# Adding the two value parts of attention heads 0 to 12 ahead of the back transposes

## What was changed

In heads 0 to 12 (`JOINED = 13`) the value bank of each half is still copied whole to `OS`, which now has three places. Two DMAs of 64 rows then move the low part's rows of the first half and the high part's rows of the second half to the other 64 partitions of `OC`. GpSimd adds there, 64 rows at a time, so that `OC` holds the sums of half 0 in rows 0 to 63 and of half 1 in rows 64 to 127. One `back` unit of three transposes replaces two, one copy by ScalarE replaces two, and GpSimd multiplies the whole head at once (`finish_joined`). The last three heads work as before. The back unit of head h stands in slot 5 of head h + 2 (slot 3 of head 14 for head 12). The inverse row sums are made in slot 3. The edge row's high copy on ScalarE moves from slot 0 to slot 5 of head 14, its low part on GpSimd from slot 3 of head 14 to slot 1 of head 15.

```diff
@@ -68,6 +68,9 @@
 SCALES = tuple(FIRST + 8 + 4 * i for i in range(4))
 
 
+JOINED = NH - 3
+
+
 def schedule():
 
 
@@ -79,10 +82,8 @@
             units.append(("bits", 1, 0))
         if h + 2 < NH and t == 4:
             units.append(("bits", h + 2, 0))
-        if 0 < h < NH - 2 and t == 3:
-            units.append(("back", h - 1, 0))
-        if 1 < h < NH - 1 and t == 1:
-            units.append(("back", h - 2, 1))
+        if 1 < h < NH - 1 and t == (3 if h == NH - 2 else 5):
+            units.append(("back", h - 2, 0))
         if h >= NH - 2 and t == 5:
             units.append(("back", h - 1, 0))
         if h == NH - 1 and t == 2:
@@ -138,10 +139,12 @@
     halfpi = put("halfpi", [P, 1])
     tail = used[0] + 4 * 2 * DM
     OL2 = put("OL2", [P, 2, HALF, P], F32, tail - 4 * 2 * DM)
-    OS2 = put("OS2", [P, HALF, D])
-    used[0] = tail
-    tail = used[0]
-    OS = put("OS", [P, 2, HC])
+    OC = OL2[:, 1].rearrange("p j d -> p (j d)")
+    OS = put("OS", [P, 3, HC])
+
+    def value_rows(h, c):
+        return OS[:, 2 if c else h % 2]
+
     un_at = used[0]
     UN = put("UN", [P, 2, DM])
     region = used[0]
@@ -351,6 +354,8 @@
                    "pv": sem("s_os"),
                    "back": sem("s_ol")}
         s_sum = sem("s_sum")
+        s_join = sem("s_join")
+        s_across = sem("s_across")
         s_x = sem("s_x")
         s_mr = sem("s_mr")
         s_bl = sem("s_bl")
@@ -559,6 +564,13 @@
                     sp.dma_start(QM[D:D + NM, b, c].bitcast(F32), MR[row:row + NM].bitcast(F32)).then_inc(s_mask, 16)
                     sp.dma_start(KM[D:D + NM, b, c].bitcast(F32), MR[row + NM:row + 2 * NM].bitcast(F32)).then_inc(s_mask, 16)
 
+            def move_across(h):
+                sp.wait_ge(emptied["pv"], 2 * (h + 1))
+                if h:
+                    sp.wait_ge(s_ring, done["back", h - 1, 0])
+                sp.dma_start(OC[D:P], value_rows(h, 1)[0:D]).then_inc(s_across, 16)
+                sp.dma_start(OC[0:D], value_rows(h, 0)[D:P]).then_inc(s_across, 16)
+
             load_qk(0)
             sp.dma_start(E[:, NE - 1, :], qk[NH]).then_inc(s_turned, 16)
             load_qk(1)
@@ -576,6 +588,8 @@
                 if h + 1 < NH:
                     load_v(h + 1)
                     move_bits(h + 1)
+                if 1 < h < JOINED + 2:
+                    move_across(h - 2)
             for n in [*range(EARLY), *range(AGAIN, NRAW), *range(EARLY, AGAIN), *range(NRAW, len(pieces))]:
                 kind, f = pieces[n]
                 if last_use[n] is not None:
@@ -637,17 +651,37 @@
                 pool.wait_ge(s_mask, 64 * (h - 1))
                 nc.gpsimd.tensor_scalar(MR[:], MB[0:MC], paired[:, 0:1], paired[:, 1:2], ALU.is_gt, ALU.mult).then_inc(s_mr, 1)
 
+            def join(h):
+                pool.wait_ge(s_across, 32 * (h + 1))
+                if h + 4 < NH:
+                    pool.wait_ge(s_top, 2 * (h + 4))
+                else:
+                    pool.wait_ge(s_mr, h + 2)
+                nc.gpsimd.tensor_tensor(OC[D:P], OC[D:P], value_rows(h, 1)[D:P], ALU.add).then_inc(s_join, 1)
+                pool.wait_ge(s_join, 2 * h + 1)
+                nc.gpsimd.tensor_tensor(OC[0:D], OC[0:D], value_rows(h, 0)[0:D], ALU.add).then_inc(s_join, 1)
+
+            def finish_joined(h):
+                st = slice(h * QT % NSTAT, h * QT % NSTAT + QT)
+                row = (h // H) * QT
+                pool.wait_ge(emptied["back"], h + 1)
+                pool.wait_ge(s_inv, 2 * (h + 1))
+                nc.gpsimd.tensor_tensor(X[:, row:row + QT, (h % H) * D:(h % H + 1) * D].rearrange("p (c j) d -> p j c d", c=2),
+                                        OL2[:, 0].rearrange("p j (c d) -> p j c d", c=2),
+                                        einv[:, st].rearrange("p (c j) -> p j c", c=2).unsqueeze(3).to_broadcast([P, HALF, 2, D]),
+                                        ALU.mult).then_inc(s_x, 2)
+
             def finish(h, i):
                 half = 2 * h + i
+                two = OL2[:, 1 - i]
                 st = slice((half * HALF) % NSTAT, (half * HALF) % NSTAT + HALF)
                 row = (h // H) * QT + i * HALF
-                pool.wait_ge(emptied["back"], half + 1)
-                if half:
-                    pool.wait_ge(s_x, half)
-                nc.gpsimd.tensor_tensor(OS2[:], OL2[:, i, :, 0:D], OL2[:, i, :, D:P], ALU.add).then_inc(s_sum, 1)
-                pool.wait_ge(s_sum, half + 1)
+                pool.wait_ge(emptied["back"], nth["back", h, i])
+                pool.wait_ge(s_x, half)
+                nc.gpsimd.tensor_tensor(two[:, :, 0:D], two[:, :, 0:D], two[:, :, D:P], ALU.add).then_inc(s_sum, 1)
+                pool.wait_ge(s_sum, half - 2 * JOINED + 1)
                 pool.wait_ge(s_inv, 2 * (h + 1))
-                nc.gpsimd.tensor_tensor(X[:, row:row + HALF, (h % H) * D:(h % H + 1) * D], OS2[:],
+                nc.gpsimd.tensor_tensor(X[:, row:row + HALF, (h % H) * D:(h % H + 1) * D], two[:, :, 0:D],
                                         einv[:, st].unsqueeze(2).to_broadcast([P, HALF, D]), ALU.mult).then_inc(s_x, 1)
 
             def split_v(h):
@@ -731,7 +765,7 @@
 
             def first_edge_low():
                 pool.wait_ge(s_xh, 1)
-                pool.wait_ge(s_even, 2)
+                pool.wait_ge(s_el, 1)
                 nc.gpsimd.tensor_tensor(XHL[LOW:LOW + 1, 0:LH + 1], FX[:, 0:LH + 1], XHL[0:1, 0:LH + 1].bitcast(F32),
                                         ALU.subtract).then_inc(s_xl, 1)
                 pool.wait_ge(s_xl, 1)
@@ -784,9 +818,12 @@
                     split_top(h + 2)
                 if (h, t) == (NH - 1, 0):
                     finish(NH - 3, 0)
-                if slot and t == 2:
-                    if h > 1 and h != NH - 1:
-                        finish(h - 2, 1)
+                if slot and t == 1 and 1 < h < JOINED + 2:
+                    join(h - 2)
+                if (h, t) == (NH - 2, 4):
+                    finish_joined(h - 2)
+                if (h, t) == (NH, 2):
+                    finish(NH - 2, 1)
                 if (h, t) == (NH - 1, 3):
                     finish(NH - 3, 1)
                 if (h, t) == (NH, 1):
@@ -797,10 +834,12 @@
                     even_part()
                     odd_part()
                     even_low_part()
-                if slot and t == 3 and h and h not in (NH - 2, NH - 1):
-                    finish(h - 1, 0)
+                if (h, t) == (NH, 3):
+                    finish(NH - 1, 0)
                 if slot and t == 4 and h + 1 < NH:
                     split_v(h + 1)
+                if slot and t == 5 and 1 < h < NH - 2:
+                    finish_joined(h - 2)
                 if (h, t) in ((9, 5), (10, 5), (11, 5)):
                     fold_part(h - 9, False)
                 if (h, t) in ((12, 5), (13, 5), (14, 1)):
@@ -809,13 +848,12 @@
                     fold_first_edge()
                 if (h, t) == (14, 2):
                     fold_even()
-                if (h, t) == (14, 3):
-                    first_edge_low()
                 if (h, t) == (14, 5):
                     fold_odd()
                 if (h, t) == (15, 0):
                     fold_even_split()
                 if (h, t) == (15, 1):
+                    first_edge_low()
                     fold_odd_split()
                 if (h, t) == (15, 3):
                     token_part(0, FRONT, False)
@@ -944,9 +982,15 @@
                 if pv is not None and pv[2] == HALF - 1:
                     h, c, _ = pv
                     act.wait_ge(s_pv, 2 * h + c + 1)
-                    if h:
-                        act.wait_ge(s_ring, done["back", h - 1, c])
-                    nc.scalar.activation(OS[:, c, :], OT, ACT.Copy).then_inc(emptied["pv"], 1)
+                    if c and h > JOINED:
+                        act.wait_ge(s_ring, done["back", h - 1, 1])
+                    elif c and h:
+                        act.wait_ge(s_join, 2 * h - 1)
+                    elif h > JOINED + 1:
+                        act.wait_ge(s_ring, done["back", h - 2, 0])
+                    elif h > 1:
+                        act.wait_ge(s_join, 2 * (h - 1))
+                    nc.scalar.activation(value_rows(h, c), OT, ACT.Copy).then_inc(emptied["pv"], 1)
                 if tile is not None:
                     t = tile % NSTAT
                     act.wait_ge(s_sb, 2 * (tile + 1))
@@ -954,7 +998,7 @@
                         act.wait_ge(s_ring, done["etb", (tile - NE) // QT, (tile - NE) % QT])
                     nc.scalar.activation(E[:, tile % NE, :], s_bank(tile)[:, 0:S], ACT.Exp, bias=bias[:, t:t + 1],
                                          scale=factor[:, t:t + 1], accum_out=esum[:, t:t + 1]).then_inc(s_exp, 1)
-                if divmod(slot - 1, QT) == (14, 0):
+                if divmod(slot - 1, QT) == (14, 5):
                     high_edge(0)
                 if divmod(slot - 1, QT) == (NH, 3):
```

(34 more changed lines are left out.)

## The computation

```python
scores = scale * np.matmul(q, k.transpose(0, 1, 3, 2))
scores = np.where(q_bucket[:, :, :, None] == k_bucket[:, :, None, :], scores, -1000000000.0)
attn = np.exp(scores - np.max(scores, axis=-1, keepdims=True))
attn = attn / (np.sum(attn, axis=-1, keepdims=True) + 1e-09)
x = np.matmul(attn, v)                       # heads side by side: (2, 768, 512)
u = x + np.real(np.fft.fft(np.fft.fft(x, axis=1), axis=2))
un = (u - mean(u)) / np.sqrt(var(u) + 1e-06)
x = u + np.maximum(un @ w_ch1, 0.0) @ w_ch2  # 512 -> 2048 -> 512
theta = x @ w_theta
u = x + w_tok_r @ (x * cos(theta)) + w_tok_i @ (x * sin(theta))   # tokens mixed, 768 x 768
out = u + np.maximum(u @ w_ch, 0.0)
```

## The kernel as it stood

| what | us |
|---|---|
| median of 3 runs | 712.54 (712.08 to 713.35) |
| the profiled execution | 711.05 |
| its span in the trace | 709.2 |
| TensorE busy | 699.0 (99%) |
| VectorE busy | 404.1 (57%) |
| ScalarE busy | 336.3 (47%) |
| GpSimd busy | 327.2 (46%) |

### One profiled run, no edit

How to read it: one execution, slowest core, us unless ns; L and a number is a source line. 1 busy time by engine, 2 the same in 40 slices (tenths; PEclk the granted TensorE clock), 3 DMA queues, 4 the chain that set the end, 5 groups by cost and what they waited for, 6 DMA issues and landing times.

```text
span 709.2 us, 10751 instructions
## 1 busy us (share of the span) xinstructions
PE 699.0 (99%) x3730; PEld 603.1 (85%) x3730; DVE 404.1 (57%) x825; ACT 336.3 (47%) x680; POOL 327.2 (46%) x315
## 2 busy tenths in 40 slices
PE   7999999999999999999999999999999999999998
PEld 4999999999989898888888888888888888888887
DVE  6999999999989577332121121212425467745443
ACT  6999999999989564332111111111242433222111
POOL 7788888899989689552000000110053645211100
PEclk9999999999999999999999999999999999999999
DMA  6566445435441123220000001110012120000002
GB/s 181 141 176 164 125 127 147 113 96 150 103 121 33 47 75 105 74 90 15 1 1 0 1 1 44 38 45 0 1 51 83 44 68 16 1 30 16 16 31 89
DMA packets 41352, 47.18 MB, mean 67 GB/s; under 512 B 16118, under 2 KB 29268, under 8 KB 41300
## 3 DMA queue, kind: packets, MB, share of 16 engines
q1 hardware_dynamic: 37860, 42.37, 20.9%
q0 software_dynamic: 3296, 4.09, 2.5%
q10 hardware_dynamic: 144, 0.05, 0.0%
HBM read 29.23 MB, written 3.15 MB: 46 GB/s over the span
## 4 chain that ended last, share of the span: by engine, by line
PE 91%; POOL 3%; issue 2%; DVE 2%; DMA 1%; ACT 0%; POOLq 0%; ACTq 0%; DVEq 0%
PE PS L1080 21%; PE PS L1082 21%; PE PS L1081 21%; PE PS L1173 8%; PE PS L1224 4%; PE PS L1225 4%; PE PS L1243 4%; PE PS L1244 4%; PE PS L1335 1%; PE PS L1191 1%; PE PS L1260 1%; PE PS L1186 1%; POOL OS L647 1%; DMA const<-in_projb_dram 0%; POOL X L650 0%
## 5 line engine op out<-in xcount | busy, mean ns | idle before, releaser
L1629 DVE SCALAR_TENSOR_TENSOR HL<-PS,HH 128x512 fp32r<-128x512 f32 x48 | 33.1, 691 | 154.4 <-ACT HH L1066 154.4
L1066 ACT ACTIVATE HH<-PS 128x512 fp32r<-128x512 f32 x48 | 28.7, 598 | 183.0 <-PE PS L1082 183.0
L955 ACT ACTIVATE E<-PS,bias,factor 128x768 f32<-128x768 f32 x96 | 95.5, 995 | 10.0 <-DVE factor L1477 5.0
L1483 DVE TENSOR_TENSOR ETL<-PS,ETH 128x384 fp32r<-128x384 f32 x192 | 97.2, 548 | 2.2 <-ACT ETH L942 2.2
L1474 DVE TENSOR_REDUCE negmax<-PS 128x1 f32<-128x768 f32 x96 | 90.8, 946 | 8.8 <-PE PS L1225 8.8
L942 ACT ACTIVATE ETH<-PS 128x384 fp32r<-128x384 f32 x192 | 84.1, 494 | 1.1 <-PE PS L1173 0.8
L1173 PE MATMUL PS<-ident,E 128*128 128x128 f32 x576 | 79.6, 273 | 1.1 <-DVE ETL L1483 0.8
L1080 PE MATMUL PS<-UTH,W 128*128 128x512 f32 x192 | 75.7, 394 | 0.0
L1082 PE MATMUL PS<-UTH,W 128*128 128x512 f32 x192 | 74.9, 390 | 0.0
L1081 PE MATMUL PS<-UTL,W 128*128 128x512 f32 x192 | 74.8, 389 | 0.0
L1082 PE MATMUL PS<-W2H,HL 128*128 128x512 f32 x192 | 74.7, 389 | 0.0
(11 more groups left out here) (216 smaller groups left out, 1533.2 us busy)
## 6 DMA issues: line engine op xcount, KB each, us to landing
RAW<-in_moe_w_ch_dram SPq DMA_DIRECT2D x32, 256.0 KB, 2.7
QK<-in_qk_dram SPq DMA_DIRECT2D x16, 384.0 KB, 4.2
VR<-in_v_dram SPq DMA_DIRECT2D x16, 192.0 KB, 2.7
QM<-TOPH SPq DMA_DIRECT2D x15, 192.0 KB, 2.8
KM<-TOPL SPq DMA_DIRECT2D x15, 192.0 KB, 3.1
TOPL<-QM SPq DMA_DIRECT2D x15, 192.0 KB, 3.2
TOPH<-TOPH SPq DMA_DIRECT2D x15, 192.0 KB, 3.4
out_dram<-fin SPq DMA_DIRECT2D x11, 256.0 KB, 2.0
```

The lines of the kernel that those rows point to most:

```text
L955: nc.scalar.activation(E[:, tile % NE, :], s_bank(tile)[:, 0:S], ACT.Exp, bias=bias[:, t:t + 1], scale=factor[:, t:t + 1], accum_out=esum[ ...
L1483: nc.vector.tensor_tensor(ETL[where], blocks(ring(unit_no[kind, h, t])[:, 0:HC]), ETH[where].bitcast(F32), ALU.subtract).then_inc(emptied[ ...
```

## Forecast, written ahead of the run

TensorE was taken to set the pace in attention, GpSimd close behind, and TensorE to bound the rest. Terms: -4.4, +2.3 given back, -0.3 for the edge copy, 2.4 us less: 710.1 us, range 707.9 to 712.4.

## Timing with the edit

Slower: a run takes 1.9% more time than it did.

The changed kernel takes 725.04 us (median of 4 runs, 724.19 to 727.68) against 712.89 us (4 runs beside them) before: ratio 1.0193, 95% interval 1.0177 to 1.021. It is 12 us slower, where 710.1 us was forecast. The profiled execution spans 722.0 us against 709.2 us.

A forecast was written before the change was run, and what follows sets the result against it.

The forecast's parts named there:

- The saving on TensorE: Attention, 13 heads: one group of three back transposes fewer per head, 0.34 us each, 4.4 us saved.
- The cost of GpSimd's work: GpSimd in each joined head: two 64-row additions and one longer multiplication replace two of each, 0.8 us more per head.
- room in heads 2 to 8: GpSimd, heads 2 to 8: it has room for the estimated 0.8 us more work per head.
- the lag from head 9 on: GpSimd, already full with folding parts: head grows to 14.1 to 14.3 us, TensorE wants 13.5; 2.3 us given back in sum.
- The tie: GpSimd's finishing multiplication in slot 5 is tied to the late back transpose; no size of its own given.
- the strongest way to slower: From head 9: GpSimd's lag stalls mask product and ScalarE's value copy, tail 1.5 us later; about 714.0 us; slower 0.10.
- The forecast stall of the mask product: TensorE, heads 11 to 13: mask product waits for GpSimd's splitting of next keys and queries, giving back about 2 us.
- The row DMAs: Transfers of 96 KB each in the joined heads: most of a head to land, should cost nothing.
- The edge copy: Head 14: moving it removes ScalarE's wait for the blank table's 2.80 us transfer; 0.3 us less.

## Afterwards

### Why the prediction was wrong

**The main cause: a loop of waits through three engines, closed by the change.** Once per head, GpSimd's first 64-row addition releases ScalarE's copy of the value bank (one place for the second half's rows). The copies in order behind it free the PSUM bank that TensorE's back transposes need. ScalarE copies the transposes, and that releases GpSimd's multiplication, in front of which nothing of the next head may run. One turn takes 14.39 us (5.20 us from addition to multiplication, 9.19 us from there to the next addition), where TensorE took 13.81 us before and can do with 13.58 us now. In heads 10 to 13 the folding part of 1.29 us lies inside the loop and the turn is 15.65 us. Heads 4 to 13 cost 11.6 of the 12.8 us by which the span grew: 4.3 us in heads 4 to 9 and 7.4 us in heads 10 to 13.

That it is the loop, and not the amount of work, was shown from four sides. With GpSimd's second addition cut to a fiftieth of its columns, 0.8 us less work per head outside the loop, the kernel took 725.4 us and the heads were as long as before that cut. With the same work in another order, the folding part in front of GpSimd's wait, it took 721.8 us, and heads 11 and 12 fell to 14.4 us. With the multiplication of heads 0 to 6 put behind the next head's splitting it took 722.9 us, and heads 8 and 9 fell to 13.58 us. With a second place for the second half's rows, so that ScalarE need not wait for the addition, it took 721.0 us, and heads 10 to 13 fell from 15.65 to 14.99 us. With these last two together, heads 4 to 9 took 82.4 us against 87.1 us in the changed kernel and 82.8 us before: there the whole loss is gone, with GpSimd doing the same work.

**A second limit, hidden under the loop.** VectorE's six-column inverse of the row sums waited for a running GpSimd operation, up to 0.9 us per head. With its place moved alone, the kernel took 726.4 us and heads 4 to 13 were no shorter. With the second place for the value rows as well, it took 718.4 us against 721.0 us, and heads 4 to 8 fell from 14.30 to 13.89 us. So this wait adds nothing to the measured loss while the loop is closed, but takes back part of what cutting the loop gives.

**The saving on TensorE: 4.4 us forecast.** The prediction took a group of three back transposes for 0.34 us, and 13 of them fall away. In the kernel before that price holds: six slots of 2.07 us, the mask product's 0.69 us and two groups at 0.34 us make the 13.8 us of a head. But with the loop cut the shortest heads took 13.58 us, 0.23 us less than before and not 0.34 us: the group that is left makes its slot 2.50 us long, 0.43 us over the others. So the term was about a third too large, some 3.0 us in 13 heads by that figure, and in the kernel as changed none of it came through. Why the group costs more in its new place was not tested.

**The cost of GpSimd's work: 0.8 us per head forecast, 0.64 us measured.** The additions took 1.02 and 1.00 us, as estimated; the multiplication over 384 columns took 0.84 us, not twice the 0.51 us of half of it.

**The step that failed: idle time taken for room.** What failed is what was made of this sum of work. The prediction compared GpSimd's sum of work with TensorE's head, found room in heads 2 to 8, and counted only the lag from head 9 on, 2.3 us given back in its sum (about 2 us in its text). But GpSimd had idle time and was the limit all the same: it waited about 1.57 us in each head in front of the multiplication, and heads 4 to 8, which were to shrink to 13.5 us, took 14.54 us. For the heads with folding parts the prediction put GpSimd's work at 14.1 to 14.3 us. That was right (15.65 us less the wait of 1.57 us is 14.1 us), but the wait comes on top of the work, and the head took 15.65 us.

**The tie was seen and not followed.** The prediction said that the multiplication in slot 5 ties GpSimd to the late back transposes, and named the value copy's wait for the addition as the strongest way to slower, at 714 us and from head 9 on. Each was taken as a wait of its own with its own slack. Followed from GpSimd over ScalarE and TensorE back to GpSimd, they are one turn: 8.2 us from scaling to the end of splitting, the addition, ScalarE's copies and exponentials, the transposes, the multiplication. All of its durations but those of the two new GpSimd operations stood in the trace of the kernel before, and these two were estimated closely enough. The forecast stall of the mask product came too, about 1.0 us in each of heads 10 to 13 where 2 us in all were forecast, but beside the longer wait of the value copy.

**The row DMAs: right.** Each transfer of 96 KB landed 2.2 us after its issue, and the additions did not wait for them.

**The edge copy: right in place, nothing in the time.** Moved alone in the kernel before, it shortened head 14 on TensorE by 1.3 us, and the kernel took 711.9 us against 712.1 us, ratio 1.0005 (0.9992 to 1.0017). GpSimd's last write of `X` ended only 0.25 us earlier, which fits GpSimd's own list setting the end of attention.

**What stays open.** The fastest variant took 718.4 us, still 6 us more than before, and 5.0 us of that lie in heads 10 to 13, which took 15.0 to 15.1 us wherever only the value copy's wait was cut there. Part of it is work: GpSimd's 14.1 us in such a head are more than the 13.81 us that the whole head took before, so the change would not have gained there even without any wait. The trace names the rest: GpSimd's splitting holds TensorE's mask product for 1.1 to 1.2 us, the next scores, VectorE's row maximum and ScalarE's exponential stand behind it, and in front of its multiplication GpSimd is again idle, 0.93 us. No run cut this second loop together with the first, and none put the folding part in front of the wait with the second place for the rows.

### What to carry to other kernels

Before moving work to an engine that seems to have room, draw the waits of one iteration as a graph, including the program order of each engine, and look for a path that leaves the engine and comes back to it one iteration later; the sum of durations along it is a floor for the iteration, however idle each engine on it is. Here the floor was 14.39 us, with GpSimd idle for 1.57 us of it. A wait for another engine's late result should stand behind the work that others wait for, not in front of it, and independent work should fill the wait: here a change of order alone gave 3.3 us. When cutting a loop gives less than the loop's excess, look for the next limit right under it.

### What the runs showed of the hardware

An instruction of VectorE over six columns took 0.83 to 1.06 us in six heads of the changed kernel where it met a long GpSimd subtraction, ending 0.02 or 0.03 us after it each time, and 0.16 us where GpSimd was idle. It is an addition of a constant with input and output in SBUF. With the loop cut, moving it out of GpSimd's way was worth about 2.6 us (721.0 to 718.4 us). By the Trainium skill, page "SBUF — State Buffer", section "Who interferes with whom", VectorE's `tensor_scalar` can run in a mode that uses the port pair it shares with GpSimd, and then whoever issues first holds the pair for the whole instruction while the other fully blocks. The trace agrees: in the kernel with the second place for the rows, GpSimd's subtraction in head 8 had begun 1.03 us before VectorE's instruction and was not slowed (1.84 us, as in the kernel before), and VectorE's instruction ended with it.

A multiplication on GpSimd over 128x384 took 0.84 us and two over 128x192 took 0.51 us each, so joining two into one saved 0.18 us. An addition over 64 partitions took as long as a subtraction over 128 with the same columns (1.00 to 1.02 us over 64x384, 1.01 us over 128x384): half the partitions saved nothing.
